# A gated linear attention ahead of two expert layers: slots of y, order of the weight pieces and of ScalarE's work, v without padding, identity products at batch edges

## The edit

y has three slots in place of two, and a chunk's copy waits for the store of three chunks before. The weight pieces are issued one a chunk, piece n-3 in chunk n, and the last three behind the loop; before, the first batch issued two a chunk and the later ones piece n in chunk n, behind a semaphore wait. ScalarE's tanh of the chunk two ahead now stands right behind the copy of yT, and f behind the copy of y, ahead of the copy of u; before, both stood behind u. v comes from an array without padding (48 columns a head in place of 64), so the products L1318 write 48 rows of each half, and VectorE clears the four PSUM banks once at the start. Five identity products stand ahead of the wait for `at` where the chunk finished is the first or last of a batch.

```diff
--- before.py
+++ after.py
@@ -11,7 +11,7 @@
 AX = mybir.AxisListType
 
 
-def build(nc, q_dram, k_dram, v_dram, f_dram, wg_dram, zqk_dram, vpad_dram, wfirst_dram, w12_dram, out_dram):
+def build(nc, q_dram, k_dram, v_dram, f_dram, wg_dram, zqk_dram, vrow_dram, wfirst_dram, w12_dram, out_dram):
 
     P = 128
     B, H, S, D = q_dram.shape
@@ -39,7 +39,7 @@
     PARTS = P // (B * H)
     DE = D // PARTS
     PER_STEP = 5
-    FILL = 0
+    FILL_EDGE = 5
     STORE_LAG = 5
 
 
@@ -149,7 +149,7 @@
         tile_row = sb("tile_row", [P, NT], where=att)
         big = ExitStack()
         zqk = sb("zqk", [P, SLOTS, 3, NP, C], where=big)
-        vin = sb("vin", [P, SLOTS, H, DP], where=big)
+        vin = sb("vin", [P, SLOTS, H, D], where=big)
         f = sb("f", [P, 1 + NP * (C + 1)], where=big)
         after = sb("after", [P, NP, C + 1], where=big)
         over = sb("over", [P, NP, C + 1], where=big)
@@ -162,7 +162,7 @@
         u = sb("u", [P, NP, D], where=big)
         sdec = sb("sdec", [P, 2, NP, D], where=big)
         yT = sb("yT", [P, 2, NP // 2, C], where=big)
-        y = sb("y", [P, 2, DM], where=big)
+        y = sb("y", [P, SLOTS, DM], where=big)
         big.close()
 
         steps_mem = ExitStack()
@@ -310,7 +310,7 @@
         z_loaded = [sem(f"z_loaded{i}") for i in range(SLOTS)]
         qk_loaded = [sem(f"qk_loaded{i}") for i in range(SLOTS)]
         v_loaded = [sem(f"v_loaded{i}") for i in range(SLOTS)]
-        y_stored = [sem(f"y_stored{i}") for i in range(2)]
+        y_stored = [sem(f"y_stored{i}") for i in range(SLOTS)]
         ready = sem("route_consts")
         pc = sem("pool_const")
         vc = sem("vec_step")
@@ -433,7 +433,7 @@
             return zqk_dram[bass.ds(n, 1), a, 0:rows].rearrange("o d w j t -> d (o w) j t")
 
         def values(n):
-            return vpad_dram[bass.ds(n, 1)].rearrange("o t h d -> (o t) h d")
+            return vrow_dram[bass.ds(n, 1)].rearrange("o t h d -> (o t) h d")
 
         def piece(p):
             return bass.ds(p * HALF_PIECE, HALF_PIECE)
@@ -464,8 +464,8 @@
         def redo_act(act):
             ok = act.value_load(sound[0:1, 0:1], min_val=0, max_val=1)
             with act.If(ok < 1):
-                for s in range(2):
-                    act.wait_ge(y_stored[s], 8 * NT)
+                for s in range(SLOTS):
+                    act.wait_ge(y_stored[s], 16 * NT // SLOTS)
                 with act.Fori(1, GROUPS + 1) as g:
                     times = bass.ds(g * TG - TG, TG)
                     for part in range(PARTS):
@@ -585,17 +585,15 @@
                         sp.wait_ge(y_done, n - SLOTS)
                         load_v(n - 1, (c - 1) % SLOTS)
                     if not first or c >= STORE_LAG:
-                        store_y(n - STORE_LAG, (c - STORE_LAG) % 2)
-                    if first:
-                        load_piece(n - SLOTS, c - SLOTS)
-                    else:
-                        sp.wait_ge(w_first_hi, n - NC + 1)
-                    load_piece(n, c)
+                        store_y(n - STORE_LAG, (c - STORE_LAG) % SLOTS)
+                    load_piece(n - SLOTS, (c - SLOTS) % NC)
                 if last:
+                    for p in range(NT - SLOTS, NT):
+                        load_piece(p, p % NC)
                     sp.wait_ge(y_done, NT - SLOTS)
                     load_v(NT - 1, (NT - 1) % SLOTS)
                     for n in range(NT - STORE_LAG, NT):
-                        store_y(n, n % 2)
+                        store_y(n, n % SLOTS)
             batches(sp, body)
             sp.dma_start(w_raw[:, COL_OUT:COLS], wfirst_dram[:, COL_OUT:COLS]).then_inc(w_out_loaded, 16)
 
@@ -767,8 +765,8 @@
                     nc.gpsimd.indirect_dma_start(out=xg[:, t, :], out_offset=None, in_=x_dram,
                                                  in_offset=bass.IndirectOffsetOnAxis(ap=idx[:, col:col + 1], axis=0)).then_inc(gathered[t], 16)
 
-            for s in range(2):
-                pool.wait_ge(y_stored[s], 8 * NT)
+            for s in range(SLOTS):
+                pool.wait_ge(y_stored[s], 16 * NT // SLOTS)
             pool.wait_ge(idx_set, 1)
             gather(0)
             pool.wait_ge(w_neg, FIRST_PIECES)
@@ -790,10 +788,13 @@
 
         @block.scalar
         def _(act):
-            def tanh(bi, c):
+            def half_tanh(bi, c):
                 z = zqk[:, c % SLOTS, 0]
                 act.wait_ge(z_loaded[c % SLOTS], bi * (32 * NC // SLOTS) + 32 * (c // SLOTS + 1))
                 nc.scalar.activation(z, z, ACT.Tanh, scale=0.5).then_inc(tanh_done, 1)
+
+            def decay(bi, c):
+                z = zqk[:, c % SLOTS, 0]
                 n = bi * NC + c
                 if isinstance(n, int) and n == 0:
                     act.wait_ge(scans_ready, 1)
@@ -810,9 +811,9 @@
             def y_over(bi, c, n):
 
                 act.wait_ge(y_turned, n + 1)
-                if not isinstance(n, int) or n >= 2:
-                    act.wait_ge(y_stored[c % 2], bi * (8 * NC) + 16 * (c // 2))
-                nc.scalar.copy(y[:, c % 2, :].rearrange("p (j n) -> p j n", j=NP), yl[:, :, 0:2 * D]).then_inc(y_copied, 1)
+                if not isinstance(n, int) or n >= SLOTS:
+                    act.wait_ge(y_stored[c % SLOTS], bi * (16 * NC // SLOTS) + 16 * (c // SLOTS))
+                nc.scalar.copy(y[:, c % SLOTS, :].rearrange("p (j n) -> p j n", j=NP), yl[:, :, 0:2 * D]).then_inc(y_copied, 1)
                 nc.scalar.copy(l_parts[:, bass.ds(n, 1)].rearrange("p o j e -> p (o j) e"), yl[:, :, 2 * D:2 * D + E]).then_inc(l_kept, 1)
 
             def round_piece(p):
@@ -836,7 +837,8 @@
                     negate_piece(p)
 
             for c in range(2):
-                tanh(0, c)
+                half_tanh(0, c)
+                decay(0, c)
 
             def body(bi, first, last):
                 for c in range(NC):
@@ -845,6 +847,9 @@
                     if older:
                         yT_over(n - 1)
                     splitting = not first or c >= PIECE_LAG
+                    ahead = not last or c < NC - 2
+                    if ahead and older:
+                        half_tanh(bi + (c + 2) // NC, (c + 2) % NC)
                     if splitting:
                         piece_loaded(bi, c)
                         round_piece(n - PIECE_LAG)
@@ -853,15 +858,18 @@
                         nc.scalar.copy(ks[:].rearrange("p h d -> p (h d)"), pt).then_inc(ks_done, 1)
                     if older:
                         y_over(bi if c > 0 else bi - 1, (c - 1) % NC, n - 1)
+                        if splitting:
+                            act.wait_ge(w_first_hi, n - PIECE_LAG + 1)
+                        if ahead:
+                            decay(bi + (c + 2) // NC, (c + 2) % NC)
                     if c < NC - 1:
                         act.wait_ge(u_done, bi * (NC - 1) + c + 1)
                         if older:
                             act.wait_ge(state_done, bi * (NC - 1) + c)
                         nc.scalar.copy(u[:], pu).then_inc(u_copied, 1)
-                    if splitting:
-                        act.wait_ge(w_first_hi, n - PIECE_LAG + 1)
-                    if not last or c < NC - 2:
-                        tanh(bi + (c + 2) // NC, (c + 2) % NC)
+                    if not older:
+                        half_tanh(0, 2)
+                        decay(0, 2)
                     if splitting:
                         negate_piece(n - PIECE_LAG)
                 if last:
@@ -1016,6 +1024,7 @@
             nc.vector.memset(seed_laid[:].rearrange("p (j t) -> p j t", t=C + 1)[:, :, C:C + 1], 1.0).then_inc(seed_set, 1)
             dve.wait_ge(seed_set, 2)
             nc.vector.tensor_copy(seed_pairs, seed_laid[:].bitcast(F32)).then_inc(scans_ready, 1)
+            nc.vector.memset(ps[:, 1:5, 0:2 * C], 0.0).then_inc(scans_ready, 1)
             nc.vector.memset(lowest[:], 1.0).then_inc(lowest_done, 1)
 
             flat = lambda t: t[:].rearrange("p e i -> p (e i)")
@@ -1046,7 +1055,7 @@
                 dve.wait_ge(l_kept, kept)
                 nc.vector.tensor_reduce(L[:, tiles], l_parts[:, tiles].rearrange("p i j e -> p i e j"), AX.X, ALU.add).then_inc(l_copied, 1)
 
-            dve.wait_ge(scans_ready, 3)
+            dve.wait_ge(scans_ready, 4)
             decays(0, 0, True)
             scaled(0, 0)
 
@@ -1307,15 +1316,15 @@
             def inside(n, c, final=False):
 
                 out = py_last if final else py
-                if not final:
-                    for i in range(FILL):
+                if not final and c in (0, NC - 1):
+                    for i in range(FILL_EDGE):
                         nc.tensor.matmul(pt[:, 0:P], ident[:], ident[:], start=True, stop=True)
                 pe.wait_ge(at_done, 2 * n + 2)
                 if not final and (not isinstance(n, int) or n >= 1):
                     pe.wait_ge(yT_copied, n)
                 for j in range(NP):
                     for a in range(2):
```

(6 more changed lines are left out.)

## What the kernel has to compute

```python
# q, k, v, f_logit: (4, 8, 768, 48) float32
f = 1.0 / (1.0 + np.exp(-f_logit))
state = np.zeros((B, H, D, D))
for t in range(S):
    state = f[:, :, t, :, None] * state + np.einsum('bhd,bhe->bhde', k[:, :, t], v[:, :, t])
    y[:, :, t] = np.einsum('bhd,bhde->bhe', q[:, :, t], state)
x = y.transpose(0, 2, 1, 3).reshape(B * S, H * D)
x = _moe_ref(x, w_gate, w1, w2)      # routing, then relu(x @ w1[e]) @ w2[e]
h = x @ w_in
return (h * np.cos(h)) @ w_out
```

## The kernel as it stood

| what | value |
|---|---|
| median of 3 runs | 843.38 us (840.68 to 848.75) |
| the profiled execution | 846.13 us, its span 844.4 us |
| mean granted TensorE clock | 0.975 |
| TensorE busy (matmul) | 785.8 us, 93% |
| VectorE busy | 482.7 us, 57% |
| ScalarE busy | 469.6 us, 56% |
| attention | from 0 to about 148 us |
| routing, up to the first expert product | from about 148 to 225 us |

### Its profile

The page is one execution under the profiler, slowest core; times in us unless marked ns, Lnnn a source line. Parts: engine busy times, 40 slices in busy tenths (PEclk is TensorE's granted clock), DMA queues, the critical chain, the costliest instruction groups (busy, mean ns, idle before and its releaser), DMA issues.

```text
span 844.4 us, 15540 instructions
## 1 busy us (share of the span) xinstructions
PE 785.8 (93%) x5614; PEld 759.7 (90%) x5614; DVE 482.7 (57%) x973; ACT 469.6 (56%) x889; POOL 117.3 (14%) x200
## 2 busy tenths in 40 slices
PE   4898988777799999999999999999999999999995
PEld 4777776676699999999999999999999999999995
DVE  7889987777326625551663366156426624561662
ACT  4667866555528724942783386259427724942542
POOL 7422213000300120002012000201110120001001
PEclk9889989899899999999999999999999999999998
DMA  9988974960561814342362416144331714250000
GB/s 213 267 242 252 252 206 121 293 133 2 115 183 59 150 56 150 60 91 82 123 126 66 160 15 135 56 149 81 77 128 68 149 56 149 47 102 29 1 1 29
DMA packets 27801, 98.67 MB, mean 117 GB/s; under 512 B 4400, under 2 KB 7472, under 8 KB 25840
## 3 DMA queue, kind: packets, MB, share of 16 engines
q0 software_dynamic: 8480, 40.90, 23.1%
q1 hardware_dynamic: 19280, 57.24, 22.5%
HBM read 88.68 MB, written 9.44 MB: 116 GB/s over the span
## 4 chain that ended last, share of the span: by engine, by line
PE 76%; DVE 5%; issue 1%; POOL 0%; DMA 0%; ACT 0%; DVEq 0%; POOLq 0%; ACTq 0%
PE ps L1485 24%; PE ps L1487 24%; PE ps L1486 24%; PE ps L1408 2%; PE ps L1480 1%; PE ps L1397 1%; DVE junk L1167 1%; DVE junk L1146 1%; DVE ohl L1241 0%; DMA xg<-x_rows,idx 0%; DVE nth L1108 0%; PE ps L1304 0%; DVE Vx L1118 0%; POOL xg L767 0%; DVE at L1068 0%
## 5 line engine op out<-in xcount | busy, mean ns | idle before, releaser
L1485 PE MATMUL ps<-m_hi,w_hi 128*128 128x384 f32 x384 | 130.7, 340 | 0.2 <-DVE m_lo L1266 0.2
L1487 PE MATMUL ps<-w_hi,h_lo 128*128 128x384 f32 x384 | 129.7, 338 | 0.0
L1486 PE MATMUL ps<-w_lo,h_hi 128*128 128x384 f32 x384 | 129.3, 337 | 0.0
L1486 PE MATMUL ps<-m_lo,w_hi 128*128 128x384 f32 x384 | 129.0, 336 | 0.0
L1487 PE MATMUL ps<-m_hi,w_lo 128*128 128x384 f32 x384 | 129.0, 336 | 0.0
L1485 PE MATMUL ps<-w_hi,h_hi 128*128 128x384 f32 x384 | 128.9, 336 | 0.0
L1253 DVE SCALAR_TENSOR_TENSOR h_lo<-ps,h_hi 128x384 fp32r<-128x384 f32 x64 | 35.7, 557 | 151.7 <-ACT h_hi L938 151.7
L938 ACT ACTIVATE h_hi<-ps 128x384 fp32r<-128x384 f32 x64 | 31.5, 492 | 145.2 <-PE ps L1487 145.2
L1273 DVE TENSOR_TENSOR h_lo<-turn,h_hi 128x384 fp32r<-128x384 f32 x128 | 70.9, 554 | 57.6 <-ACT h_hi L961 57.6
L971 ACT ACTIVATE turn<-ps,quarter 128x384 f32<-128x384 f32 x128 | 73.6, 575 | 46.2 <-PE ps L1487 46.0
L965 ACT ACTIVATE turn<-turn 128x384 f32<-128x384 f32 x128 | 67.5, 527 | 42.4 <-DVE turn L1283 42.4
(11 more groups left out here) (238 smaller groups left out, 1514.8 us busy)
## 6 DMA issues: line engine op xcount, KB each, us to landing
w_lo<-in_w_dram POOLq DMA_DIRECT2D x16, 1536.0 KB, 11.1
w_raw<-in_w_dram SPq DMA_DIRECT2D x14, 1536.0 KB, 6.9
zqk<-in_zqk_dram SPq DMA_DIRECT2D x42, 192.0 KB, 3.8
vin<-in_vpad_dram SPq DMA_DIRECT2D x24, 256.0 KB, 4.1
w_raw<-in_wfirst_dram SPq DMA_DIRECT2D x24, 256.0 KB, 4.7
w_lo<-in_wfirst_dram POOLq DMA_DIRECT2D x2, 3072.0 KB, 25.8
x_rows<-y SPq DMA_DIRECT2D x24, 192.0 KB, 3.9
zqk<-in_zqk_dram SPq DMA_DIRECT2D x42, 96.0 KB, 4.0
```

The lines of the kernel that those rows point to most:

```text
L1485: nc.tensor.matmul(out, w[0], x[0], start=first, stop=False)
L1486: nc.tensor.matmul(out, w[0], x[1], start=False, stop=False)
L1487: return nc.tensor.matmul(out, w[1], x[0], start=False, stop=last)
```

## A guess before measuring

The prediction took VectorE's 10.9 us of waits for f in the attention as the ceiling; 3.3 (store) + 3.5 (clock) + 1.5 (order) - 0.5 (identity products) = 7.8 us faster, giving 835.6 us, range 831 to 842.

## Timing with the edit

Run time went down by 0.55%.

The changed kernel took 837.83 us (median; 836.58 to 843.49) against 842.88 us for the kernel before (839.56 to 848.75). The ratio is 0.9945 with a 95% interval of 0.9928 to 0.9963: 4.6 us, or 0.55%, faster.

A forecast was written before the change was run, and what follows sets the result against it.

The forecast's parts named there:

- two causes: Attention: the wait for the store of y, 3.3 us, and the dips of TensorE's clock, 3.5 us, both to be won.
- the third: Attention, ScalarE: the reorder of tanh and f takes about 1.5 us of the small waits left.
- its waits for f are the ceiling: Attention, first 148 us: VectorE waits 10.9 us in 12 places for ScalarE's f; no more can be won.
- everything behind the attention stays as it is: After the first 148 us: the change leaves the later stages unchanged, with no gain or loss there.
- the wait for the store: Attention: y's copy waits for an earlier store, making scans late; three slots and fewer early weight pieces win 3.3 us.
- the dips of the clock: Attention: TensorE at clock 0.60, and 0.68 from 110 to 120 us; first goes, second shrinks, about 3.5 us won.
- the charge of 0.5 us: Attention: identity products, 5 x 0.165 us at seven places, mostly while TensorE waits, cost 0.5 us.
- 10.9 us as what could be won from the attention: Attention: VectorE's waits for f, 10.9 us in 12 places, taken as the ceiling of the gain.
- The rival in the forecast: Attention: new order and identity products delay TensorE and state, 0.2 us in each of 24 chunks: 848 us; no separate chance.

## Review

### Why the prediction was right on the outcome and wrong on its reasons

The forecast was 835.6 us, 7.8 us faster, in a range of 831 to 842. Measured were 837.8 us and a gain of 4.6 us. That the time fell into the range is in part luck: 6.8 of the 7.8 us stood on two causes that gave next to nothing between usual executions (those near their kernel's median), and the third, put at 1.5 us, gave 5.3 us in the attention.

**The main cause of the gain is ScalarE's order: tanh and f ahead of the copy of u.** With the order of before put back into the changed kernel, it took 841.05 us, a ratio of 0.9991 (0.9969 to 1.0013) to the kernel before. The three slots of y with the unpadded v, alone on the kernel before, gave 842.06 us (0.9986; 0.9968 to 1.0004); leaving the identity products out of the changed kernel gave 837.69 us against 837.83 with them. The profiles show where. A scan starts each of VectorE's chunks; the columns give the start of the fourth and of the last, the 20 intervals between them, the end of the attention and the length of the routing, in us:

| profile | fourth scan | last scan | between | attention ends | routing |
|---|---|---|---|---|---|
| kernel before, first profile (dips of the clock) | 21.69 | 134.08 | 112.39 | 147.54 | 77.61 |
| kernel before, second profile | 22.23 | 126.39 | 104.16 | 139.85 | 80.98 |
| kernel before, identity products added in the routing | 21.80 | 126.37 | 104.57 | 139.84 | 79.33 |
| kernel before, with y's slots and unpadded v | 23.75 | 127.61 | 103.86 | 141.06 | 80.36 |
| changed kernel with the order of before | 23.45 | 128.12 | 104.67 | 141.57 | 77.55 |
| changed kernel, first profile | 23.02 | 123.59 | 100.57 | 137.04 | 84.79 |
| changed kernel, second profile | 22.30 | 122.85 | 100.55 | 136.29 | 80.73 |
| changed kernel, identity products added in the routing | 22.11 | 122.70 | 100.59 | 136.15 | 79.43 |
| changed kernel without its identity products | 21.41 | 121.97 | 100.56 | 135.41 | 80.66 |

Without dips the 20 intervals take 103.9 to 104.7 us in all four profiles with the old order, and 100.6 us in all four with the new one, whatever else differs. The order alone on the kernel before was not tried, nor tanh and f moved one without the other. How the order acts is seen in one chunk of each kernel's second profile, whose times lie near the medians. The kernel before, ScalarE's u, tanh (L796) and f (L803), and VectorE's scan:

```profile
78.00 0.32 ACT L860 COPY u<-ps 128x192 f32<-128x192 f32 x1
...
78.21 0.63 ACT L796 ACTIVATE zqk<-zqk 128x512 f32<-128x512 f32 x1
...
78.53 0.68 DVE L1042 TENSOR_TENSOR qt<-zqk,b 128x512 f32<-128x512 f32 x1
78.88 0.63 ACT L803 ACTIVATE f<-zqk 128x512 f32<-128x512 f32 x1
...
79.54 1.23 DVE L1029 TENSOR_TENSOR_SCAN after<-f,ps 128x516 f32<-128x516 f32 x1 [0.32 <-ACT f L803]
```

The changed kernel, tanh (L794), f (L804), u, the scan, and GpSimd's update of the state:

```profile
79.38 0.64 ACT L794 ACTIVATE zqk<-zqk 128x512 f32<-128x512 f32 x1
...
81.97 0.64 ACT L804 ACTIVATE f<-zqk 128x512 f32<-128x512 f32 x1
82.12 0.68 DVE L1051 TENSOR_TENSOR qt<-zqk,b 128x512 f32<-128x512 f32 x1
82.50 0.32 ACT L869 COPY u<-ps 128x192 f32<-128x192 f32 x1
82.72 1.22 DVE L1038 TENSOR_TENSOR_SCAN after<-f,ps 128x516 f32<-128x516 f32 x1
...
83.03 0.59 POOL L740 TENSOR_TENSOR state<-u,sdec 128x192 f32<-128x192 f32 x1 [3.84 <-ACT u L869]
```

Before, f started 0.35 us behind the product qt of VectorE and ended after it, and the scan waited 0.32 us. Now tanh has been done 2 us ahead, f starts 0.15 us before qt, and the scan follows qt at once. The 20 intervals from the fourth scan on took 104.2 us before (22.23 to 126.39, 5.21 each) and 100.6 us after (22.30 to 122.85, 5.03 each): 3.6 us. That is the gain between these two executions, 841.65 and 838.12 us. It is also nearly as far as this goes: behind its third scan the changed kernel's VectorE never waits for f, and its intervals of 5.0 to 5.1 us are its own work (busy 9.86 of 10 us).

**Right:** that VectorE sets the pace and that its waits for f are the ceiling. In the second profile of the kernel before these waits are 4.7 us, of which the changed kernel has 1.5 us left. That everything behind the attention stays as it is was right between the usual executions (routing 80.98 and 80.73 us, experts 619.07 and 619.38).

**Wrong: the sizes of the causes, three terms of the sum.** I put 3.3 us on the wait for the store and 3.5 us on the dips of the clock, and only 1.5 us on the order. All three were read from one trace, that of an execution of 846.1 us, 3.3 us above the kernel's median of 842.9. In a second profile of the same kernel, at 841.65 us, the waits for the store are 1.9 us in place of 4.3, the clock never falls in the attention, VectorE's waits for f are 4.7 us in place of 10.9, and the attention ends at 139.85 us, not 147.54. One of three profiles with this attention has the dips, and 11 of the 38 other executions of the kernel before whose clock was recorded have a mean clock as low as 0.974 to 0.976, at 843.6 to 846.9 us; where theirs fell, no profile shows. So the dips are real but belong to the slower executions, and the median is hardly paid for taking them away. Taking away the store's waits gave a few tenths at most: with three slots of y and unpadded v alone the 20 intervals took 103.86 us against 104.16 and 104.57.

The order was worth more than all of the gain left. With the order of before put back, the last scan started at 128.12 us and not at 122.85, 5.3 us later: 4.1 us in the 20 intervals, and 1.2 us ahead of them, where the fourth scan waited 1.19 us for f and now does not. The routing happened to be 3.2 us shorter in that profile, so that its execution was only 2.0 us slower (840.15 and 838.12); by the medians it is 3.2 us (841.05 and 837.83). The rest of the change, the order left out, made the attention 1.7 us longer than in the second profile of the kernel before (141.57 and 139.85).

**Wrong: 10.9 us as what could be won from the attention.** The first profiles do show the attention 10.5 us shorter, and 7.2 of it lost again in the routing, at a clock of 0.76 in place of 0.89. It is not that the change pushes TensorE into half clock there. With identity products added in the routing it took 79.3 us in the kernel before and 79.4 in the changed one, and without them 81.0 and 80.7. Each execution has its own pattern of half clock: the changed kernel has 0.972 at 843.4 and 843.5 us, 0.978 at 837.3 to 839.5 us, and 0.982 at 836.6 us as clock of the whole span. Pairing an unlucky execution of one kernel with one of another shows differences that neither has as a rule. But it is not the execution alone: with the order of before put back into the changed kernel 7 of 10 executions had 0.982 or more, against 2 of 20 of the changed kernel and 2 of 38 of the kernel before. So a gain or loss in one stage need not reach the total whole. What decides the pattern was not settled.

**Wrong: the price of an identity product, and what it buys.** I took 0.165 us from the transposes of k (0.66 us for four). But an identity product counts as two matmuls in the trace, and five take 1.30 us at full clock, 0.26 each. In the first chunk TensorE is still at half rate and they took 2.50 us. Both are from the second profile of the changed kernel:

```profile
14.56 2.50 PE L1321 MATMUL ps<-ident 128*128 128x128 f32 x10
...
40.10 1.30 PE L1321 MATMUL ps<-ident 128*128 128x128 f32 x10
```

The ones of the first chunk were on the path: VectorE's next mask waited 0.71 us for the products q k behind them. Where the attention ended at 137.04 and 136.29 us with them, it ended at 135.41 without, and no dip came. The other six places cost nothing, as the 20 intervals show (100.56 us without them, 100.55 and 100.57 with). So the charge of 0.5 us should have been about 1 us, all in the first chunk, for no return. The 0.9 us in the attention is not seen in the medians (837.69 and 837.83).

**The rival in the forecast**, that tanh ahead of ks and f ahead of u delay u and the state, did not come: in the chunk above GpSimd's update of the state now waits for u, where it waited for qt before, yet VectorE is not held up.

The later and evener weight pieces were not tried on their own. Together with y's slots, unpadded v and the identity products, but with the old order, they left the time at 0.9991 of the kernel before, and the 20 intervals at 104.67 us against 103.86 with the slots and v alone. So no gain of theirs is seen.

The Trainium skill says in TensorE: Matmul & The Clock Gate, under "What's actually happening", that the clock gate of the array is set by how busy it has been and passes either half or all of the pulses. This case's traces agree on the two rates: 24 of the same transposes take 2.9 us in one round and 5.0 us in the next. Which activity decides between them, no run here shows.

### What to carry to other kernels

Before a dip of the clock or a long wait is priced as gain, see whether the profiled execution lies near the kernel's median; here it was 3.3 us above, and a second profile took 6.2 of the 10.9 us of waits away. What repeats in chunk after chunk (waits of 0.2 to 0.5 us, 3.6 us over 20 intervals) was the safer money: put the work that the pacing engine waits for (here f) ahead of work that has slack (here u), and do its independent part (tanh) as soon as its input is there. A product that is only there to keep TensorE busy is not free while it runs at half rate ahead of work on the path, and its price is to be read from a row of the same form.

### What the runs showed of the hardware

In the rounds of the routing half clock came without a wait of TensorE over 1.6 us ahead of it. In the changed kernel's first profile a round from 160.3 us ran its 24 transposes in 2.9 us behind a wait of 1.49 us, and the next round, the same instructions behind a wait of 0.83 us, in 5.0 us. The clock had fallen before these transposes already: six identity products from 168.9 us, behind small products and waits of at most 0.55 us, took 2.32 us, where the same six took 1.61 us at 179.9 us in the second profile. So the longer wait was not the one behind which the clock fell.

Twice as many identity products in each round raised the mean clock of the routing only from 0.81 to 0.87, behind either attention. They did hold the full rate for the transposes, in all five rounds of both kernels (the last 20 in 2.38 us), but ran at half rate themselves in some rounds, 24 records in 4.57 us against 2.94, and they are on the path: such a round took 12.8 us from transposes to transposes, against 11.6 us in a round without them at full rate. Of the 4.2 us that two slow rounds of transposes cost (5.0 against 2.9 us each), 1.3 us came off the changed kernel's routing and 1.7 us off that of the kernel before.

At the start of the kernel TensorE's rate rose at different points in different executions. The rows below are of the second profiles, first the kernel before and then the changed one:

```profile
16.44 2.08 PE L1353 MATMUL ps<-qt,kt 48*128 48x128 f32 x16
```

```profile
18.51 1.16 PE L1362 MATMUL ps<-qt,kt 48*128 48x128 f32 x16
```

The product q k takes 2.08 us at half and 1.16 us at full rate. The granted clock of these stretches reads 1.00 in the windows of the profile (10 to 20 us), so at the start of a kernel the durations have to be read, not the clock's column.
